# Linear attention and two MLPs: another order of units in and pairs out in two blocks of the first MLP

**Trace summary.** The page is one execution under the profiler, slowest core; times in us unless marked ns, Lnnn a source line. Parts: engine busy times, 40 slices in busy tenths (PEclk is TensorE's granted clock), DMA queues, the critical chain, the costliest instruction groups (busy, mean ns, idle before and its releaser), DMA issues.

```text
span 998.7 us, 15625 instructions
## 1 busy us (share of the span) xinstructions
PE 985.0 (99%) x5728; PEld 940.3 (94%) x5728; DVE 584.5 (59%) x937; ACT 414.7 (42%) x674; POOL 544.9 (55%) x557
## 2 busy tenths in 40 slices
PE   7999999999999999999999999999999999999998
PEld 6899999989999999999999999999899999999997
DVE  5688777965454454544545456555655555555555
ACT  4877777875445333252333633333321113021110
POOL 4833333599998731645317998999921342531111
PEclk9999999999999999999999999999999999999999
DMA  7222223316769755554542735875985556665531
GB/s 203 77 75 73 80 78 116 124 62 235 262 248 358 290 190 175 205 192 167 190 174 101 270 137 230 301 276 235 356 305 206 200 222 220 222 239 215 191 116 63
DMA packets 45216, 191.77 MB, mean 192 GB/s; under 512 B 22240, under 2 KB 24288, under 8 KB 32096
## 3 DMA queue, kind: packets, MB, share of 16 engines
q1 hardware_dynamic: 45008, 190.72, 53.6%
q10 hardware_dynamic: 144, 0.20, 0.1%
HBM read 134.81 MB, written 56.10 MB: 191 GB/s over the span
## 4 chain that ended last, share of the span: by engine, by line
PE 93%; DVE 2%; POOL 1%; ACT 1%; issue 1%; SPq 1%; DMA 0%; DVEq 0%; ACTq 0%
PE y_ps L727 20%; PE ab_ps L704 16%; PE y_ps L731 15%; PE d_ps L704 12%; PE b_ps L704 9%; PE a_ps L704 6%; PE num_ps L627 5%; PE proj_ps L578 4%; PE kv_ps L597 4%; PE q_tr_ps L609 1%; POOL x_ops L368 1%; DVE den L1014 1%; PE kv_ps L591 1%; DMA a_raw<-w_in 0%; SPq L451 0%
## 5 line engine op out<-in xcount | busy, mean ns | idle before, releaser
L345 POOL TENSOR_TENSOR g_split<-hid,g_split 128x384 fp32r<-128x384 f32 x168 | 166.5, 1018 | 315.3 <-ACT g_split L943 315.3
L1114 DVE TENSOR_TENSOR x<-y_ps,x 128x384 f32<-128x384 f32 (+1 forms) x258 | 155.2, 603 | 127.1 <-PE y_ps L727 81.1
L727 PE MATMUL y_ps<-g_split,dn_w 128*128 128x384 f32 x1152 | 203.3, 334 | 0.4 <-DVE x L1111 0.4
L727 PEld LDWEIGHTS y_ps<-g_split,dn_w 128*128 128x128 f32 x1152 | 200.0, 188 | 0.7 <-DVE x L1111 0.7
L704 PE MATMUL ab_ps<-x_ops,up_w 128*128 128x384 f32 x900 | 171.2, 335 | 0.0
L704 PEld LDWEIGHTS ab_ps<-x_ops,up_w 128*128 128x128 f32 x900 | 157.9, 188 | 1.2
L731 PE MATMUL y_ps<-dn_w,g_split 128*128 128x512 f32 x648 | 150.1, 390 | 0.0
L731 PEld LDWEIGHTS y_ps<-dn_w,g_split 128*128 128x128 f32 x648 | 121.3, 188 | 25.0 <-issue 0.3
L704 PE MATMUL d_ps<-x_ops,up_w 128*128 128x384 f32 x720 | 144.1, 334 | 0.0
L704 PEld LDWEIGHTS d_ps<-x_ops,up_w 128*128 128x128 f32 x720 | 126.5, 188 | 0.0
L704 PE MATMUL b_ps<-x_ops,up_w 128*128 128x384 f32 x540 | 108.1, 334 | 0.0
(11 more groups left out here) (68 smaller groups left out, 1212.6 us busy)
## 6 DMA issues: line engine op xcount, KB each, us to landing
up_w<-up_kept SPq DMA_DIRECT2D x40, 1792.0 KB, 7.4
up_kept<-up_w SPq DMA_DIRECT2D x20, 1792.0 KB, 9.2
dn_w<-dn_kept SPq DMA_DIRECT2D x28, 1024.0 KB, 4.8
dn_kept<-dn_w SPq DMA_DIRECT2D x14, 1024.0 KB, 6.7
d_raw<-w_out SPq DMA_DIRECT2D x14, 512.0 KB, 4.6
q_in<-q_t SPq DMA_DIRECT2D x8, 576.0 KB, 4.0
out<-x SPq DMA_DIRECT2D x18, 256.0 KB, 6.2
v_one<-v_n SPq DMA_DIRECT2D x32, 128.0 KB, 3.5
```

What stands on the lines that cost most here:

```text
L345: nc.gpsimd.tensor_tensor(g_split[:, q % 2, 1, at, :], hid[:, u % 3, at, :], g_split[:, q % 2, 0, at, :].bitcast(F32), ALU.subtract).then_ ...
L727: mm = nc.tensor.matmul(y_ps[:, o % 3, 0:HALF], dn_w[:, q % 2, wp, c, r % KC * P:(r % KC + 1) * P], g, start=c == 0 and m == 0, stop=c == ...
L1114: nc.vector.tensor_tensor(to, of, to, ALU.add).then_inc(y_summed, 1)
```

**Starting point.**

- Median of 3 runs: 999.18 us
- Profiled execution, its own time: 1000.49 us
- Its span: 998.7 us
- Granted TensorE clock, mean: 1.0
- TensorE busy (matmul): 985.0 us, 99%
- VectorE busy: 584.5 us, 59%
- GpSimd busy: 544.9 us, 55%
- ScalarE busy: 414.7 us, 42%
- Chain of waits that ended last: TensorE 93%, VectorE 2%, all others 1% or less each

**Computes.**

```python
def _moe_ref(x, w_in, w_out):            # first MLP: 2304 tokens, 512 -> 2048 -> 512
    h = x @ w_in
    r = np.maximum(h, 0.0)
    g = r * r
    return (g @ w_out).astype(np.float32)

def _moe2_ref(x, w_gate, w_val, w_out):  # second MLP: 512 -> 1536 -> 512
    gate = 1.0 / (1.0 + np.exp(-(x @ w_gate)))
    val = x @ w_val
    return (gate * val @ w_out).astype(np.float32)

def reference(**kwargs):
    ...
    attn_out = _attn_ref(**attn_kwargs)   # linear attention, batch 4, 8 heads, 576 tokens, 64 wide
    B, H, S, D = attn_out.shape
    x = np.ascontiguousarray(attn_out.transpose(0, 2, 1, 3)).reshape(B * S, H * D)
    x = _moe_ref(x=x, **moe_kwargs)
    return _moe2_ref(x=x, **moe2_kwargs)
```

**Modification.**

```diff
                 for p in range(n):
                     for u in units_of(q0 + p):
                         yield "up", u, q0 + p
-                    if p >= 1:
+                    if blk in (1, 2):
+                        for r in ((0,), (), (1, 2), (), (3, 4), (), (5, 6))[p - 1] if p >= 1 else ():
+                            yield "down", q0 + r, q0 + r
+                    elif p >= 1:
                         yield "down", q0 + p - 1, q0 + p - 1
                 yield "down", q0 + n - 1, q0 + n - 1
```

**Effect.** The edit cost 2.8% of the run time.

| | before | after |
|---|---|---|
| Median | 999.17 us (4 runs) | 1027.53 us (4 runs, 1026.97 to 1027.62) |
| Ratio, 95% interval | | 1.0282 (1.0266 to 1.0297) |
| Profiled execution, its own time / span | 1000.49 / 998.7 us | 1027.62 / 1025.8 us |
| Mean granted TensorE clock | 1.0 | 0.985 |
| TensorE busy (matmul) | 985.0 us, 99% | 988.1 us, 96% |

The account below looks back on a forecast made before the run. TensorE was taken to bound the kernel, with no idle time to win, so only a new wait counts: about 26 us of standstill before pair 23, on 999.2 us, forecast as 1025.5 us, range 1019 to 1031.

Parts of the forecast that it names:

- No gain to be had from the order: Both blocks: TensorE has no idle time to win; the same matmuls in another order sum to the same 124.8 us.
- GpSimd's end: Third block: GpSimd's preparation beside unit 23, old 49.6 us plus 3.9 us of differences, ends at about 592 us.
- The landing: Third block: the load of pair 23 lands some 10.3 us after its issue, at about 603 us.
- The wait: Third block: TensorE wants pair 23 at 576.97 us and stands still for about 26 us, not won back later.
- The term that was left unpriced: Third block, after the standstill: a slower restart of TensorE would add some time; no size given.

**Why the prediction was right.**

The main cause of the loss is the place of one load in SyncE's queue. The new order puts pair 21 behind unit 23, so the load of pair 23's weights, which waits for pair 21, stands behind SyncE's wait for GpSimd's preparation of the weights of unit 26, for the second MLP. It was issued at 590.88 us instead of 564.97, and TensorE stood still for 25.14 us of the 28.36 that were lost; most of the rest, 3.09 us, is the pair behind the standstill, which ran at the lower clock. That is shown from both sides: with the new order kept and the load put ahead of that wait, the kernel took 1001.12 us against 999.38; with the old order kept and only the load put behind that wait, it took 1025.94 us.

- **No gain to be had from the order.** The prediction said that the same matmuls in another order take the same 124.8 us in a block. Right. Before the change TensorE had no wait from 340 to 640 us, and two pairs out with a unit between them started 15.6 us apart. After it, up to the one wait, a pair still takes 8.32 us. The second block, which has the same new order and no preparation beside it, shows no wait and took 124.82 us.
- **GpSimd's end.** The prediction took the 49.6 us of GpSimd's work that the old trace shows from the split of unit 21 on, added the 3.9 us of differences that now fall behind it, and put the end at 592 us. It came at 589.95 us. From its start to its end this work took 52.5 us instead of 53.5; 0.6 us of the difference are short waits for ScalarE at the splits (0.83 us in the old trace, 0.23 in the new). That it began 0.9 us earlier than forecast is no step of the prediction: this execution was 0.9 us ahead from before the second block, TensorE with it.
- **The landing.** Forecast 10.3 us after the issue, from the nearest such loads; measured 10.26 us. With the preparation moved ahead, and in the old order with the load put late, it took 10.3 us as well; in the two kernels with unread matmuls in the wait it took 12.35 and 11.7 us, for a reason that is not shown. The load shared the DMA engines with the store of 1792 KB ahead of it. The Trainium skill, Perfetto Trace Analysis, section "DMA Instruction — HWDGE (DVE, Sync)", says that the profile shows a DMA instruction only from the moment when its semaphores are satisfied. The trace agrees: the load of w_gate, which needs the preparation that ended at 589.95 us, is shown from 589.98 us on, and from the store at 565.60 us until then SyncE's queue shows nothing, while the load of pair 23 could have gone at 567.68 us, as the kernel with it put ahead showed. A wait that holds a queue has to be read from the program and from when the next entry starts.
- **The wait.** Forecast about 26 us, measured 25.14 us; the difference is the work of GpSimd that was put 1.0 us too long. Moving 9.5 us of GpSimd's work from ahead of the preparation to behind it shortened the wait by 9.50 us, one for one, and the kernel took 1017.79 us. (The 26 us on 999.2 make 1025.2; the forecast says 1025.5.)
- **The term that was left unpriced.** The prediction said only that a slower restart of TensorE would add some. It added 3.09 us: pair 23 took 11.41 us instead of 8.32, with the granted clock at 0.50, the lower level, for its first 6 us. The transfers beside it are not the reason: the DMA engines were busy for 0.02 of the second half of that stretch, and the clock was still 0.50. With unread matmuls all through the wait, pair 23 took 8.32 us at clock 1.0 (one execution). The Trainium skill, TensorE: Matmul & The Clock Gate, section "What's actually happening", says that the throttled state is the default and that activity releases it; the trace agrees, 0.50 after 25.14 us without a matmul and 0.98 from 607.2 us on. This term, less the 0.9 us by which the wait was forecast too long, is why the time, 1027.53 us, lies 2 us above the forecast 1025.5 and yet inside its range of 1019 to 1031.
- **A part that the prediction did not see.** Even with the queue's hold gone, the new order leaves less room for the last load: pairs 21, 22 and 23 follow each other, there are two slots of weights, and the load may start only when pair 21 ends, one pair (8.3 us) before it is wanted; in the old order a unit lies between as well (15.6 us). It then took 9.43 us against 8.34 us, and 1.18 us of waiting stayed; the kernel took 1001.12 us, 1.0019 times the old (1.0010 to 1.0029). In the changed kernel this is hidden under the 25.14 us. Why that load took 9.43 us and not the 4.8 us that is the median of the 28 such loads of the program was not tried; the trace of that kernel shows the DMA engines fully busy from 568 to 574 us, behind the 1792 KB store that was issued at 565.53 us.

**What to carry to other kernels.**

When one order drives all engines, a new order that leaves the data's dependencies easy can still put a load behind an unrelated wait in a queue that is worked off in order: for each load that moves, list the waits that now stand ahead of it in its queue, and follow them to the engine that answers them. TensorE had no wait here and ran at its upper clock, so reordering its work could win nothing and only such new waits counted. Price a standstill of TensorE with its restart: here 3.1 us on top of 25.1 us, and about as much (3.06 us) on top of 15.6 us.

**What was not expected of the hardware.**

A pair is busy for 8.48 us in TensorE's timeline when nothing disturbs it. Behind 15.64, 23.36 and 25.14 us of standing still it took 11.38, 11.21 and 11.41 us, 2.7 to 2.9 us more, so between these lengths the cost did not grow with the wait. Behind 3.61 us it took 10.16 us, 1.7 us more, with a mean clock of 0.61 in the first 3 us; behind 1.18 us it took 8.60 us, 0.1 us more, at clock 1.00. Each of these is one profiled execution.
